# Two sets of x and h operands in the expert stage, with h clamped in place in PSUM

**Trace summary.** How to read it: one execution, slowest core, us unless ns; L and a number is a source line. 1 busy time by engine, 2 the same in 40 slices (tenths; PEclk the granted TensorE clock), 3 DMA queues, 4 the chain that set the end, 5 groups by cost and what they waited for, 6 DMA issues and landing times.

```text
span 671.2 us, 10403 instructions
## 1 busy us (share of the span) xinstructions
PE 571.8 (85%) x2960; PEld 302.9 (45%) x2961; DVE 423.4 (63%) x783; ACT 246.0 (37%) x242; POOL 225.4 (34%) x111
## 2 busy tenths in 40 slices
PE   6889984589958977979879779779986889999997
PEld 5789872234423433434334334334443444454543
DVE  4876677225497657656666666757532878777761
ACT  0424551002063413413223232251712667576652
POOL 2483722456495405314223232254406610000000
PEclk9979996779998989979899899898998999999999
DMA  8957962589966764773682693594435610000001
GB/s 320 401 177 249 364 245 78 112 215 222 219 197 203 186 180 125 178 197 69 172 258 63 155 270 75 141 250 111 109 71 154 181 52 30 16 31 16 31 20 45
DMA packets 112099, 103.83 MB, mean 155 GB/s; under 512 B 92945, under 2 KB 93073, under 8 KB 107473
## 3 DMA queue, kind: packets, MB, share of 16 engines
q1 hardware_dynamic: 100176, 47.68, 28.8%
q10 hardware_dynamic: 7344, 40.98, 17.6%
q0 software_dynamic: 4560, 14.95, 8.0%
HBM read 65.83 MB, written 15.47 MB: 121 GB/s over the span
## 4 chain that ended last, share of the span: by engine, by line
PE 60%; DVE 17%; issue 12%; DMA 5%; ACT 2%; POOL 1%; SPq 1%; ACTq 1%; DVEq 1%; POOLq 0%
PE bank L1032 27%; PE bank L1024 25%; DVE work L796 4%; DMA work<-work 3%; PE bank L988 2%; PE bank L985 2%; DVE work L637 2%; DMA rows<-qkv 2%; PE bank L1063 1%; PE bank L947 1%; DVE work L789 1%; DVE work L622 1%; DVE hun L657 1%; DVE work L797 1%; DVE work L771 1%
## 5 line engine op out<-in xcount | busy, mean ns | idle before, releaser
L544 POOL TENSOR_TENSOR raw<-raw,whi 128x2048 f32<-128x2048 f32 x36 | 150.0, 4174 | 208.6 <-ACT whi L338 204.9
L1032 PE MATMUL bank<-whi,work 128*128 (+1 forms) x640 | 157.3, 394 | 21.0 <-issue 15.4
L1024 PE MATMUL bank<-whi,work 128*128 (+1 forms) x640 | 148.9, 387 | 12.8 <-issue 8.3
L338 ACT ACTIVATE whi<-raw 128x2048 f16<-128x2048 f32 x36 | 68.0, 1906 | 211.7 <-PE bank L1024 137.2
L1032 PEld LDWEIGHTS bank<-whi,work 128*128 128x128 f16 x640 | 64.2, 101 | 102.6 <-issue 37.5
L771 DVE TENSOR_SCALAR work<-work 128x512 f16<-128x512 f16 (+1 forms) x57 | 43.3, 760 | 99.2 <-DMA work<-work 99.2
L1024 PEld LDWEIGHTS bank<-whi,work 128*128 128x128 f16 x640 | 63.5, 99 | 91.9 <-issue 19.7
L1024 PE MATMUL bank<-wlo,work 128*128 (+1 forms) x320 | 83.9, 410 | 22.9 <-DVE work L771 22.9
L344 ACT ACTIVATE wlo<-raw 128x2048 f16<-128x2048 f32 x36 | 68.5, 1903 | 52.6 <-POOL raw L544 52.6
L1032 PE MATMUL bank<-wlo,work 128*128 (+1 forms) x320 | 77.7, 387 | 1.7 <-DVE work L771 1.7
L1024 PEld LDWEIGHTS bank<-wlo,work 128*128 128x128 f16 x320 | 33.1, 104 | 66.8 <-issue 34.3
(11 more groups left out here) (132 smaller groups left out, 570.7 us busy)
## 6 DMA issues: line engine op xcount, KB each, us to landing
raw<-weights ACTq DMA_DIRECT2D x36, 1024.0 KB, 5.4
rows<-qkv SPq DMA_DIRECT2D x24, 512.0 KB, 6.7
expert_out<-work SPq DMA_DIRECT2D x28, 256.0 KB
x_by_tile<-work ACTq DMA_DIRECT2D x12, 256.0 KB, 5.3
out<-work SPq DMA_DIRECT2D x12, 256.0 KB, 2.0
expert_out<-rows SPq DMA_DIRECT2D x1, 1792.0 KB, 15.8
work<-work SPq DMA_TRANSPOSE x85
rows<-x_by_tile,slot_tok POOLq DMA_INDIRECT x33
```

Of the source, the lines that this page charges most:

```text
L338: nc.scalar.activation(whi[:, at:at + WC], raw[:, j, :], ACT.Copy).then_inc(hi_done, 1)
L544: nc.gpsimd.tensor_tensor(raw[:, j, :], raw[:, j, :], whi[:, at:at + WC], ALU.subtract).then_inc(raw_reduced, 1)
L1024: last = M(bank_q[:, a * 512:(a + 1) * 512], part[:, k, :], w[:, bass.ds(at + (k * F + a * 512), 512)], start=start and k == 0, stop=stop ...
L1032: last = M(obank, part[:, k, :], w[:, bass.ds(at + (WHALF + k * DM), DM)], start=start and k == 0, stop=stop and k == KF - 1)
```

**Timings so far.**

| | before |
|---|---|
| median of three runs, us | 679.26 |
| profiled execution: span, us | 671.2 |
| TensorE matmul busy, us (share) | 571.8 (85%) |
| VectorE busy, us (share) | 423.4 (63%) |
| ScalarE busy, us (share) | 246.0 (37%) |
| GpSimd busy, us (share) | 225.4 (34%) |
| chain of waits: TensorE, VectorE, issue, DMA | 60%, 17%, 12%, 5% |

**Reference program.**

```python
def _moe_ref(x, w_gate, w_noise, noise, w1, w2) -> np.ndarray:
    N, D = x.shape                      # 1536, 512
    E = w_gate.shape[1]                 # 8
    ...
    top2 = np.argpartition(-noisy_logits, 2, axis=1)[:, :2]
    ...
    for e in range(E):
        for k in range(2):
            mask = top2[:, k] == e
            ...
            h = np.maximum(x[mask] @ w1[e], 0.0)               # 512 -> 1024
            out[mask] += top2_w[mask, k, None] * (h @ w2[e])   # 1024 -> 512
    return out.astype(np.float32)
```

**Modification.** The turned x and h get two sets of buffers, taken in turn by even and odd tiles. The transpose of x reads the gathered rows directly, without the copy into `x_cur`, and is issued for tile t+2. The clamp of h writes back into PSUM, both halves are made from there, and the transpose of the high half is issued at the high half's own semaphore. The next `up` waits until the low half of the tile before has been made (`h_low`), since h stays in the same PSUM banks. Loops run over pairs of tiles. The buffer that the last `down` reads depends on the number of tiles: a small table is computed for it, and the last `down` has an address read from that table.

```diff
...
         xparts = [w16(256 * n, DM).rearrange("p (k t) -> p k t", t=P) for n in range(3)]
-        h_sb = w32(768, F)
-
-        x_turned_to = w16(0, 2 * DM).rearrange("p (k t) -> p k t", t=P)
-        hparts = [w16(1792 + 512 * n, F).rearrange("p (k t) -> p k t", t=P) for n in range(3)]
-        o_sb = w32(3328, DM)
-        x_cur = w16(3840, 2 * DM)
-        hrow = w16(4352, 2 * F)
+        x_turned_to = [w16(768 * q, 2 * DM).rearrange("p (k t) -> p k t", t=P) for q in range(2)]
+        xin = [[w16(768 * q + 256 * n, DM).rearrange("p (k t) -> p k t", t=P) for n in range(3)] for q in range(2)]
+        HSET = 3 * F
+        hin = w16(1536, 2 * HSET)
+        hparts = [[hin[:, q * HSET + n * F:q * HSET + (n + 1) * F].rearrange("p (k t) -> p k t", t=P)
+                   for n in range(3)] for q in range(2)]
+        o_sb = w32(5632, DM)
+        hrow = w16(6144, 2 * F)
...
-            def turn_x(t, later=True):
-                sp.wait_ge(x_taken, t + 1)
+            def turn_x(t, q, free):
+
+                sp.wait_ge(rows_gathered, t + 1)
                 sp.sem_inc(waits_over, 1)
-                if later:
-                    sp.wait_ge(h_done, t)
+                if free:
+                    sp.wait_ge(h_done, t - 1)
                 sp.sem_inc(waits_over, 1)
-                sp.dma_start(x_turned_to, x_cur, transpose=True).then_inc(x_turned, 16)
-
-            def turn_h(t, later=True):
+                sp.dma_start(x_turned_to[q], rows[:, bass.ds(t, 1), :].rearrange("p a n -> p (a n)").bitcast(F16),
+                             transpose=True).then_inc(x_turned[q], 16)
+
+            def turn_h(t, q, free):
+
+                sp.wait_ge(h_high, t + 1)
+                sp.sem_inc(waits_over, 1)
+                if free:
+                    sp.wait_ge(o_done, t - 1)
+                sp.sem_inc(waits_over, 1)
+                sp.dma_start(hparts[q][0], hrow[:, 0:F], transpose=True).then_inc(hi_turned, 16)
                 sp.wait_ge(h_low, t + 1)
                 sp.sem_inc(waits_over, 1)
-                if later:
-                    sp.wait_ge(o_done, t)
-                sp.sem_inc(waits_over, 1)
-                sp.dma_start(hparts[0], hrow[:, 0:F], transpose=True).then_inc(hi_turned, 16)
-                sp.dma_start(hparts[1], hrow[:, F:2 * F], transpose=True).then_inc(lo_turned, 16)
+                sp.dma_start(hparts[q][1], hrow[:, F:2 * F], transpose=True).then_inc(lo_turned, 16)
...
+            turn_x(0, 0, False)
+            turn_x(1, 1, False)
...
+            def expert_step(t, q, stored=True, free=True):
+                turn_x(t + 2, q, True)
+                turn_h(t, q, free)
+                if stored:
+                    store_o(t)
+
+            expert_step(0, 0, False, False)
+            expert_step(1, 1, True, False)
...
+            sp.wait_ge(ends_ready, 1)
+            turned = [sp.value_load(last_tile[0:1, q + 1:q + 2], min_val=LEAST // 2 * 16, max_val=(SLOTS + 3) // 2 * 16)
+                      for q in range(2)]
+            for q in range(2):
+                sp.wait_ge(x_turned[q], turned[q])
...
+            tiles_used = expert_end[:, E - 1:E]
+            own.mark(V.tensor_scalar(last_tile[:, 0:1], tiles_used, 1, 1, ALU.bitwise_and, ALU.bitwise_xor))
+            own.mark(V.tensor_scalar(last_tile[:, 1:2], tiles_used, 3, None, ALU.add))
+            own(V.tensor_scalar(last_tile[:, 2:3], tiles_used, 2, None, ALU.add))
+            own(V.tensor_scalar(last_tile[:, 0:1], last_tile[:, 0:1], HSET, None, ALU.mult))
+            V.tensor_scalar(last_tile[:, 1:3], last_tile[:, 1:3], 1, 4, ALU.logical_shift_right, ALU.logical_shift_left
+                            ).then_inc(ends_ready, 1)
...
-            def third(parts, turned, count, signal):
-
-                dve.wait_ge(turned, count)
-                V.tensor_scalar(flat(parts[2]), flat(parts[0]), 1.0 / LO, None, ALU.mult).then_inc(signal, 1)
-
-            def take_x(t):
-
-                dve.wait_ge(rows_gathered, t + 1)
-                V.tensor_copy(x_cur.bitcast(F32), rows[:, bass.ds(t, 1), :].rearrange("p a n -> p (a n)")
-                              ).then_inc(x_taken, 1)
+            def third_of_x(m, q):
+
+                dve.wait_ge(x_turned[q], m * 16 + 16)
+                V.tensor_scalar(flat(xin[q][2]), flat(xin[q][0]), 1.0 / LO, None, ALU.mult).then_inc(x_third, 1)
+
+            def third_of_h(m, q):
+
+                dve.wait_ge(hi_turned, m * 32 + (q * 16 + 16))
+                V.tensor_scalar(flat(hparts[q][2]), flat(hparts[q][0]), 1.0 / LO, None, ALU.mult).then_inc(h_third, 1)
...
+            def expert_step(m, q, before=True, turned=True):
+
+                t = m * 2 + q
                 dve.wait_ge(h_done, t + 1)
 
-                V.tensor_scalar(h_sb, hbank[0], 0.0, 0.0, ALU.max, ALU.max, accum_out=small[:, 0, 0:1]
-                                ).then_inc(h_taken, 1)
-                dve.wait_ge(h_taken, t + 1)
+                V.tensor_scalar(hbank[0], hbank[0], 0.0, 0.0, ALU.max, ALU.max, accum_out=small[:, 0, 0:1]
+                                ).then_inc(h_cut, 1)
+                dve.wait_ge(h_cut, t + 1)
                 scale = hsc[:, bass.ds(t, 1)]
                 own(power_of_two(small[:, 0, 0:1], hun[:, bass.ds(t, 1)], scale))
-                if before:
+                if turned:
+                    dve.wait_ge(hi_turned, t * 16)
+                V.tensor_scalar(hrow[:, 0:F], hbank[0], scale, None, ALU.mult).then_inc(h_high, 1)
+                if turned:
                     dve.wait_ge(lo_turned, t * 16)
-                own(V.tensor_scalar(hrow[:, 0:F], h_sb, scale, None, ALU.mult))
-                V.scalar_tensor_tensor(hrow[:, F:2 * F], h_sb, scale, hrow[:, 0:F], ALU.mult, ALU.subtract
+                dve.wait_ge(h_high, t + 1)
+                V.scalar_tensor_tensor(hrow[:, F:2 * F], hbank[0], scale, hrow[:, 0:F], ALU.mult, ALU.subtract
                                        ).then_inc(h_low, 1)
-                third(xparts, x_turned, t * 16 + 32, x_third)
-                take_x(t + 2)
+                third_of_x(m + q, 1 - q)
                 if before:
                     copy_o(t)
-                third(hparts, hi_turned, t * 16 + 16, h_third)
-
-            take_x(0)
-            third(xparts, x_turned, 16, x_third)
-            take_x(1)
-            expert_step(0, False)
-            with dve.Fori(1, LEAST) as t:
-                own.loop(t - 1, 4)
-                expert_step(t, True)
-                own.end(LEAST - 1)
+                third_of_h(m, q)
...
+            def up(t, m, q):
 
                 ready, at = weights_of(t)
                 pe.wait_ge(w_ready, ready)
-                pe.wait_ge(x_turned, t * 16 + 16)
-
-                pe.wait_ge(h_taken, t)
-                first_product(xparts[0], whi, hbank[0], at, start=True)
-                first_product(xparts[1], whi, hbank[0], at)
+                pe.wait_ge(x_turned[q], m * 16 + 16)
+
+                pe.wait_ge(h_low, t)
+                first_product(xin[q][0], whi, hbank[0], at, start=True)
+                first_product(xin[q][1], whi, hbank[0], at)
                 pe.wait_ge(x_third, t + 1)
-                first_product(xparts[2], wlo, hbank[0], at, stop=True).then_inc(h_done, 1)
-
-            def down(n):
+                first_product(xin[q][2], wlo, hbank[0], at, stop=True).then_inc(h_done, 1)
+
+            def down(n, q):
 
                 ready, at = weights_of(n - 1)
                 pe.wait_ge(w_ready, ready + 2)
                 pe.wait_ge(hi_turned, n * 16)
 
                 pe.wait_ge(o_copied, n)
-                second_product(hparts[0], whi, at, start=True)
+                second_product(hparts[q][0], whi, at, start=True)
                 pe.wait_ge(h_third, n)
-                second_product(hparts[2], wlo, at)
+                second_product(hparts[q][2], wlo, at)
                 pe.wait_ge(lo_turned, n * 16)
-                second_product(hparts[1], whi, at, stop=True).then_inc(o_done, 1)
+                second_product(hparts[q][1], whi, at, stop=True).then_inc(o_done, 1)
...
+            def down_last(n):
+
+                ready, at = weights_of(n - 1)
+                pe.wait_ge(ends_ready, 1)
+                half = pe.value_load(last_tile[0:1, 0:1], min_val=0, max_val=HSET)
+                pe.wait_ge(w_ready, ready + 2)
+                pe.wait_ge(o_copied, n)
+                pe.wait_ge(h_third, n)
...
+            with pe.Fori(1, LEAST // 2) as m:
+                up(m * 2, m, 0)
+                down(m * 2, 1)
+                up(m * 2 + 1, m, 1)
+                down(m * 2 + 1, 0)
...
+            down_last(used)
```

More of the change, by code:

```diff
@@ L155, in retention_moe_solu @@
         tile_wait = sb("tile_wait", [P, SLOTS], I32)
+        last_tile = sb("last_tile", [P, 3], I32)
         expert_end = sb("expert_end", [P, E], I32)
@@ L226, in retention_moe_solu @@
         row_landed, rows_gathered = [sem(f"row_landed{n}") for n in range(4)], sem("rows_gathered")
```

(113 more changed lines are left out.)

**Estimate beforehand.** The prediction took TensorE, with its pauses and the slower clock after them, to bound the expert stage. Saving 1.6 us in 27 tiles, 43 us, less about 2 us, took 679 to 638 us, range 622 to 662 us.

**Outcome.** The kernel now needs 8.9% less time.

The kernel after took 624.56 us, the median of four runs (617.05 to 641.77), and the kernel before 678.99 us on the same chip. An execution can be a few per cent slower than its kernel's usual time for no reason in the kernel; by the undisturbed executions the ratio is 0.911, with a 95% interval of 0.904 to 0.918, so about 60 us less, or about 619 us. The profiled execution took 627.99 us (span 626.1), 1.8% above the fastest, so the two traces show 45 of these 60 us.

What follows compares the result with a forecast made beforehand.

Steps and rivals of the forecast that it cites:

- The direction and the limit: Expert stage: TensorE is the nearest limit but pauses; chance 0.87 for faster by over 2%.
- The size: Whole kernel: 43 us saved in 27 of 28 tiles, less about 2 us of cost, leaves 41 us.
- the 2 us of the table: Last `down`: computing the table and reading the address from it were put at a cost of about 2 us.
- The full-speed tile: Expert stage: a tile's 48 matmuls would take 10.9 us, at 3.63 us for 16, against 12.9 us seen.
- The reason given for the pauses: Expert stage: pauses come from a round trip about two products long, with halves of 2.15 us and a 6.5 us landing.
- The second set takes x out of the round trip: Expert stage: a second set of buffers frees the round trip of x; no size of its own given.
- A half from PSUM costs like the clamp: VectorE, expert stage: each half of h made from PSUM should take about the clamp's 1.22 us.
- The tight wait of `up` for the low half: Expert stage: low half ends about 4.9 us after `up`, `down` takes 5.4 us; holds if VectorE is free.
- the way to no gain: Late VectorE makes `up` wait 1.5 to 2.5 us per tile: about 680 to 690 us; within 2% had chance 0.10.

**Why the prediction was right on the direction and too small in size.**

**The main cause, measured.** The kernel before had two stalls of about 3.5 us, each once per expert through the middle of the expert stage, and the change takes a different part against each. (1) Both halves of h were read from SBUF and stood still until GpSimd's subtraction ended (4.6 and 5.0 us in place of 0.75 and 1.28), and the third of x, next in VectorE's order, held `up` for 3.44 us. With only the halves moved to PSUM the time fell by 4.2% (651.9 us). (2) Transposes of h landed 6.5 us and more after their issue while weights were loaded, where 3.2 us is usual, and held `down`; GpSimd had a smaller part here too, since ahead of them it held the third of h to 3.07 us and the high half to 2.47. With everything but the PSUM part (two sets of buffers, the high half turned early, x turned without a copy) the time fell by 4.0% (646.4 us). Together they gave 8.9%. In the kernel before, cutting GpSimd's subtraction from 2048 columns to 16 removed the first stall (662.8 us) and cutting the weight loads to 64 columns the second (655.2 us), each leaving the other in place.

- **The direction and the limit** (TensorE should run through, with the pauses and the clock behind them as the loss): right. Undisturbed, a tile now takes 10.50 us, and the clock is 1.00 between 260 and 380 us.
- **The size is the step that failed.** The sum had one saving, 1.6 us of the 2.0 us of loss in each of 27 tiles, 43 us, and one cost, 2 us for the table and the address of the last `down`: 41 us, or 638 us, where the ratio of 0.911 means about 60 us less, or 619 us. In the two traces, 45 us apart, the tiles came out near the sum: 12.84 us each before and 11.39 us after, 1.46 us less, 39 us in all. What the sum put at nothing is the start of the stage. There the first clamp of h comes 7.7 us sooner: x is turned straight from the gathered rows, 1.1 us sooner (123.03 against 124.16 us), it has landed after 4.0 in place of 7.7 us, and the first 16 matmuls take 3.62 in place of 6.34 us, at a granted clock of 1.00 in place of 0.56. No run changed this alone, but in the four kernels that keep the copy of x the first clamp comes at 140.2 to 142.4 us, and in the four without it at 130.6 to 136.6 us. And the 2 us of the table don't show: its five small instructions are over in 0.7 us, beside the wait for the first x, though the part behind the stage is 1.8 us longer, from a cause that no run shows.
- **What stays open in the size**: the other 15 of the 60 us. The traced execution of the kernel before was among its quickest, and that of the kernel after wasn't (617.05 and 621.13 us against its 627.99), and no trace shows where the quicker ones gained. One term leaves room for it. The full-speed tile was put at 10.9 us by tripling 3.63 us for 16 matmuls; that span holds the tail of the last matmul, and 48 in a row take 10.50 us. So 2.4 us a tile were to be had and not 2.0, about 11 us over the stage. The traced execution, at 11.39 us a tile, didn't collect them.
- **The reason given for the pauses** was one round trip of h, and the halves at 2.15 us each a part of it. The mean hid three cases: of 17 high halves, eight took 0.75 us, five 2.47 us and four 4.56 us. What the slowest case held up was the third of x in front of `up`, 22.9 us in all, more than what held `down` (18.4 us in five pauses of about 3.7 us). The prediction had the row for the mean but not this wait. The 2.47 us case did belong to the round trip.
- **The second set takes x out of the round trip**: this did not matter for the stall of `up`. With two sets and the halves back in SBUF (646.4 us), the waits of 3.44 us were all there.
- **A half from PSUM costs like the clamp**: right, 1.284 against the 1.22 us that were put. The copy from SBUF is quicker for the high half when it is undisturbed (0.753 us), and slower on average.
- **The tight wait of `up` for the low half** (4.9 us against 5.4): right. In the kernel after, the low half ends about 0.25 us ahead of `up` and shows as a wait once, 0.7 us, between 200 and 400 us, so the loss of 1.5 to 2.5 us per tile that was named as the way to no gain stayed away. There is little room, though. With the second sets and the early transpose kept but both transposes issued behind the low half (637.0 us), a third of h that took 3.2 us beside GpSimd delayed the clamp, and `up` waited 0.9 us. With the halves from PSUM alone, `up` waited 0.4 to 1.2 us in eight places.

The Trainium skill, "SBUF — State Buffer", section "Who interferes with whom", says that a VectorE instruction in a two-port mode contends with GpSimd, and that whichever issued first holds the shared ports for the whole instruction while the other is blocked. By the same section of the Trainium skill an instruction with two SBUF inputs contends with a GpSimd instruction that reads SBUF, and one with at most one SBUF input outside those modes doesn't contend. The traces agree on both sides: from SBUF 4.56 and 4.97 us, begun 0.06 and about 0.6 us behind subtractions of 4.1 us, and 1.284 us on average over all tiles from PSUM. The Trainium skill, "VectorE: DVE Perf Modes", section "Why PSUM operands drop a tier", says that a float32 operand in PSUM brings the engine down to its single rate; 0.753 against 1.284 us for the same high half agrees.

**What to carry to other kernels.**

When a mean is well above the shortest instance, look at the instances: an average of 2.15 us was 0.75, 2.47 and 4.56 us in eight, five and four tiles, and the longest case held something that the mean didn't point to. Ask what stands behind a slow instruction in its engine's own order, not only who reads its result. A source in PSUM that is slower when nothing disturbs it can be the quicker one beside a busy GpSimd. If two stalls are of unlike cause, each removed alone gives its own share, but removing one can feed the other, as the cut subtraction did. And when a change also shortens the way into a stage, give that its own term: the first x was worth 7.7 us here.

**What the runs showed of the hardware.**

- A transpose of 128 x 1024 float16 by the sync queue lands in 3.2 us when little else moves (3.1 to 4.7 us with the weight loads cut). With 1 MB loads in flight the usual landing is 3.2 us too (the median with the halves from PSUM alone), but single ones took 6.6 us, 9.4 us, and 12.6 us with the subtraction cut; near 200 us in the kernel after, one took 15.9 us.
- A pass of VectorE held by GpSimd isn't slowed in proportion: two passes took 4.56 and 4.97 us beside two subtractions of about 4.1 us, whether their own length was 0.75 or 1.28 us. Passes of float16 from SBUF to SBUF are held too: the third of h, in the kernel after, takes 3.6 us in place of 0.43 in four tiles between 250 and 380 us, but off the path.
- Behind a pause of about 3.4 us TensorE mostly took 1.0 to 1.7 us more for the next 8 matmuls (2.91 to 3.59 where 1.89 is usual). Not always: behind 3.47 us of idle time at 411.49 us in the kernel after they took 1.90 us, with the granted clock at 1.00, and behind 3.44 us with the weight loads cut 1.89 us.
